# Forming three of five weight sums by an accumulating DMA in a fused attention and FFN kernel

### What does this kernel compute?

```python
def _attn_ref(q, k, v):                     # 2 x 8 heads, 576 x 64
    scores = scale * np.matmul(q, k.transpose(0, 1, 3, 2))
    kth = np.partition(scores, -32, axis=-1)[..., -32:-31]
    scores = np.where(scores >= kth, scores, -1e9)
    attn = np.exp(scores - np.max(scores, axis=-1, keepdims=True))
    attn = attn / (np.sum(attn, axis=-1, keepdims=True) + 1e-09)
    return np.matmul(attn, v)

def _moe_ref(x, w_in, w_out, alpha):        # 1152 tokens, 512 -> 2048 -> 512
    h = x @ w_in
    g = np.maximum(h, 0.0) + alpha * np.minimum(h, 0.0)
    return g @ w_out

def _moe2_ref(x, w_a, w_b, w_out):          # 1152 tokens, 512 -> 1536 -> 512
    a = x @ w_a
    b = x @ w_b
    return (a * b) @ w_out
```

### What was edited?

The sums for products 1, 6 and 7 (w11+w22, w11+w12, w21+w22) move to neighbouring slots 2, 1 and 0 of q_sum. SyncE loads their first terms from DRAM into these slots with three transfers of 128 KB (w22, w11, w11 for slots 0, 1, 2). When they have landed, GpSimd issues one transfer of 384 KB that adds the second terms, which lie one after another in DRAM (w21, w12, w22), onto them. GpSimd itself forms the two differences, for products 3 and 4. ScalarE waits for both. The raw blocks are still loaded whole. The waits for the buffer go from GpSimd to SyncE, where the first terms' loads are placed among the other loads.

```diff
--- before.py
+++ after.py
@@ -42,7 +42,7 @@
 UNITS += [(f, cb) for f in range(4, FC2 - 2) for cb in range(2)]
 UNITS += [(FC2 - 2, 0), (FC2 - 1, 0), (FC2 - 2, 1), (FC2 - 1, 1)]
 M_ORDER = (3, 2, 1, 5, 4, 6, 7)
-Q_SLOT = {1: 0, 3: 1, 4: 2, 6: 3, 7: 4, 2: 5, 5: 6}
+Q_SLOT = {7: 0, 6: 1, 1: 2, 3: 3, 4: 4, 2: 5, 5: 6}
 SUM_ORDER = ((2, 1, 5, 6, 7), (5, 2, 1, 6, 7))
 PART_ORDER = ((3, 4, 2, 1, 5, 6, 7), (3, 5, 4, 2, 1, 6, 7))
 RAWS, WOS, QS = 3, 4, 3
@@ -188,6 +188,8 @@
         olo_done = sem("olo_done")
         wohi_done = sem("wohi_done")
         wolo_done = sem("wolo_done")
+        q_first = [sem(f"q_first{s}") for s in range(QS)]
+        q_added = [sem(f"q_added{s}") for s in range(QS)]
         q_summed = sem("q_summed")
         qhi_done = sem("qhi_done")
         qlo_done = sem("qlo_done")
@@ -344,8 +346,7 @@
 
             raw = w_raw[f % RAWS]
             w11, w21, w12, w22 = raw[:, 0, 0:2, :], raw[:, 0, 2:4, :], raw[:, 1, 0:2, :], raw[:, 1, 2:4, :]
-            return {1: (w11, w22, ALU.add), 3: (w12, w22, ALU.subtract), 4: (w21, w11, ALU.subtract),
-                    6: (w11, w12, ALU.add), 7: (w21, w22, ALU.add)}[m]
+            return {3: (w12, w22, ALU.subtract), 4: (w21, w11, ALU.subtract)}[m]
 
         def cols_of(u):
             cb = UNITS[u][1]
@@ -418,6 +419,18 @@
                 if f >= RAWS:
                     sp.wait_ge(qlo_done, f - RAWS + 1)
                 sp.dma_start(w_raw[f % RAWS][:, :, :, :], w_ab[f]).then_inc(raw_in[f % RAWS], 16)
+
+            def load_first_terms(f):
+                if f < 2:
+                    sp.wait_ge(down_done, LAST_SEQ - 2 + f)
+                elif f < QS:
+                    sp.wait_ge(u_full, up_use(LAST_SEQ) + 1)
+                else:
+                    sp.wait_ge(product_done, 7 * unit_of(f - QS, 1) + 7)
+                w11, w22 = w_ab[f, :, 0, 0:2, :], w_ab[f, :, 1, 2:4, :]
+                sp.dma_start(q_sum[f % QS][:, Q_SLOT[7], :, :], w22).then_inc(q_first[f % QS], 16)
+                sp.dma_start(q_sum[f % QS][:, Q_SLOT[6], :, :], w11).then_inc(q_first[f % QS], 16)
+                sp.dma_start(q_sum[f % QS][:, Q_SLOT[1], :, :], w11).then_inc(q_first[f % QS], 16)
 
             def load_wo(f):
                 if f >= WOS:
@@ -466,21 +479,30 @@
             load_raw(0)
             sp.wait_ge(slope_done, LAST_SEQ - 1)
             load_raw(1)
+            load_first_terms(0)
+            load_first_terms(1)
             sp.wait_ge(u_full, up_use(LAST_SEQ) + 1)
             load_raw(2)
+            load_first_terms(2)
             load_wo(0)
             sp.wait_ge(slope_done, LAST_SEQ + 1)
             load_wo(1)
             sp.wait_ge(down_done, LAST_SEQ + 1)
             load_wo(2)
             load_wo(3)
-            for f in range(RAWS, RAWS + 4):
+            for f in range(RAWS, RAWS + 3):
                 load_raw(f)
+            load_first_terms(3)
+            load_first_terms(4)
+            load_raw(RAWS + 3)
+            load_first_terms(5)
             for f in range(WOS, FC2, 2):
                 load_wo(f)
                 load_wo(f + 1)
-                for n in range(f + 3, min(f + 5, FC2)):
-                    load_raw(n)
+                for n in range(f + 3, min(f + 5, FC2 + 1)):
+                    if n < FC2:
+                        load_raw(n)
+                    load_first_terms(n - 1)
             for t in range(TILES):
                 sp.wait_ge(o_added, TILES * (GROUPS - 1) + t + 1)
                 sp.dma_start(out[t * P:(t + 1) * P, :], o_sb[:, t, :]).then_inc(stored, 16)
@@ -597,14 +619,12 @@
                 nc.gpsimd.tensor_tensor(y_sum[1][:, m - 1, :, :], one, two, sign).then_inc(y_summed_late, 1)
 
             def sums_of_q(f):
+                pool.wait_ge(q_first[f % QS], 48 * (f // QS + 1))
+                added = q_sum[f % QS][:, 0:3, :, :].rearrange("p m k n -> p (m k n)")
+                rest = w_ab[f].rearrange("p c k n -> p (c k n)")[:, 2 * P:8 * P]
+                nc.gpsimd.dma_start(added, rest, accum_op=ALU.add).then_inc(q_added[f % QS], 16)
                 pool.wait_ge(raw_in[f % RAWS], 16 * (f // RAWS + 1))
-                if f < 2:
-                    pool.wait_ge(down_done, LAST_SEQ - 2 + f)
-                elif f < QS:
-                    pool.wait_ge(u_full, up_use(LAST_SEQ) + 1)
-                else:
-                    pool.wait_ge(product_done, 7 * unit_of(f - QS, 1) + 7)
-                for m in (1, 3, 4, 6, 7):
+                for m in (3, 4):
                     one, two, sign = w_terms(f, m)
                     last = nc.gpsimd.tensor_tensor(q_sum[f % QS][:, Q_SLOT[m], :, :], one, two, sign)
                 last.then_inc(q_summed, 1)
@@ -896,6 +916,7 @@
 
             def hi_of_q(f):
                 act.wait_ge(q_summed, f + 1)
+                act.wait_ge(q_added[f % QS], 16 * (f // QS + 1))
                 nc.scalar.activation(q_hi[f % QS][:, 0:5, :, :], q_sum[f % QS][:, 0:5, :, :], ACT.Copy)
                 nc.scalar.activation(q_hi[f % QS][:, 5:7, :, :], w_pure(f), ACT.Copy).then_inc(qhi_done, 1)
 
```

### What does the profiler show before the change?

One profiled execution on the slowest core, in us unless ns is written; L12 is line 12 of the kernel. 1 busy time (PEld: TensorE's weight loads), 2 busy tenths in 40 slices (PEclk: granted clock), 3 DMA queues, 4 the chain that ended last, 5 costly groups with the idle time before them and its releaser, 6 DMA issues.

```text
span 636.3 us, 11677 instructions
## 1 busy us (share of the span) xinstructions
PE 595.8 (94%) x4332; PEld 492.9 (77%) x4332; DVE 513.2 (81%) x1004; ACT 365.6 (57%) x666; POOL 314.5 (49%) x337
## 2 busy tenths in 40 slices
PE   8686699999999999999998999979998999999997
PEld 6564576676788877887777878779887999999896
DVE  6999999999999999999999227786556656666544
ACT  3899676687887787877676625452441333332220
POOL 0036244428677544545545521863864564657331
PEclk9998799999999999999999999999999999999999
DMA  8999482332223412234231142130021121201003
GB/s 281 359 397 386 148 302 59 102 116 85 61 80 115 142 46 82 69 106 133 80 113 42 38 116 67 66 133 1 0 67 34 34 67 35 66 1 34 2 0 149
DMA packets 32679, 67.07 MB, mean 105 GB/s; under 512 B 2800, under 2 KB 10992, under 8 KB 32496
## 3 DMA queue, kind: packets, MB, share of 16 engines
q1 hardware_dynamic: 32480, 66.27, 31.6%
q10 hardware_dynamic: 144, 0.07, 0.0%
HBM read 52.69 MB, written 13.63 MB: 104 GB/s over the span
## 4 chain that ended last, share of the span: by engine, by line
DVE 56%; PE 35%; issue 4%; POOL 3%; ACT 1%; DMA 1%; SPq 0%; DVEq 0%; POOLq 0%
DVE top L984 26%; DVE work L992 24%; PE ps L1464 6%; PE ps L1465 6%; PE ps L1466 6%; PE ps L1483 4%; PE ps L1484 4%; PE ps L1485 4%; POOL q_sum L609 1%; DVE q_lo L1060 1%; PE ps L1331 1%; DVE top L1008 1%; DMA yT<-y_dram 1%; PE ps L1333 1%; PE ps L1332 1%
## 5 line engine op out<-in xcount | busy, mean ns | idle before, releaser
L984 DVE MAX8 top<-work 128x8 f32<-128x576 f32 x210 | 149.2, 758 | 0.0
L1464 PE MATMUL ps<-y_hi,q_hi 128*128 128x256 f32 (+1 forms) x336 | 100.7, 300 | 7.9 <-DVE q_lo L1060 3.9
L914 ACT ACTIVATE m_sb<-ps 128x256 f32<-128x256 f32 (+1 forms) x72 | 29.2, 410 | 132.5 <-PE ps L1466 132.4
L992 DVE MATCH_REPLACE8 work<-top,work 128x576 f32<-128x576 f32 x140 | 103.7, 753 | 0.0
L1465 PE MATMUL ps<-y_lo,q_hi 128*128 128x256 f32 (+1 forms) x336 | 100.0, 298 | 0.0
L1466 PE MATMUL ps<-y_hi,q_lo 128*128 128x256 f32 (+1 forms) x336 | 100.0, 298 | 0.0
L1464 PEld LDWEIGHTS ps<-y_hi,q_hi 128*128 128x128 f32 x336 | 64.4, 192 | 10.3 <-DVE q_lo L1060 5.2
L685 ACT ACTIVATE p_sb<-s_sb,ends 128x576 f32<-128x576 f32 x72 | 55.9, 779 | 25.6 <-POOL span L516 25.6
L609 POOL TENSOR_TENSOR q_sum<-w_ends 128x256 f32<-128x256 f32 x60 | 57.3, 985 | 20.5 <-PE ps L1333 20.1
L513 POOL TENSOR_SCALAR ends<-top 128x4 f32<-128x4 f32 x36 | 7.1, 197 | 120.7 <-DVE top L984 105.6
L1079 DVE TENSOR_TENSOR m_sb<-ps,m_sb 128x256 f32<-128x256 f32 (+1 forms) x24 | 11.0, 457 | 67.4 <-PE ps L1466 54.2
(11 more groups left out here) (125 smaller groups left out, 1613.6 us busy)
## 6 DMA issues: line engine op xcount, KB each, us to landing
v_sb<-in_v SPq DMA_DIRECT2D x36, 320.0 KB, 2.9
s_dram<-keep_sb SPq DMA_DIRECT2D x16, 576.0 KB, 6.2
s_sb<-s_dram SPq DMA_DIRECT2D x16, 576.0 KB, 4.1
k_sb<-in_kT SPq DMA_DIRECT2D x23, 288.0 KB, 3.1
w_ends<-in_w_ab SPq DMA_DIRECT2D x12, 512.0 KB, 3.5
win_raw<-in_w_in SPq DMA_DIRECT2D x4, 1024.0 KB, 8.6
wout_raw<-in_w_out SPq DMA_DIRECT2D x4, 1024.0 KB, 9.9
wo_sum<-in_w_o SPq DMA_DIRECT2D x12, 256.0 KB, 2.9
```

What stands on the lines that cost most here:

```text
L984: largest = nc.vector.max(top32[:, pair.par, c, 8 * r:8 * r + 8], work[:, c, :] if r else s_sb[:, pair.slot, c, :])
L992: nc.vector.match_replace(work[:, c, :], top32[:, pair.par, c, 8 * r:8 * r + 8], work[:, c, :] if r else s_sb[:, pair.slot, c, :], -3.0e38)\
L1464: nc.tensor.matmul(place, w_hi, t_hi, start=opens and k == 0, stop=False, skip_group_check=True)
```

### What were the times without the change?

| | before |
|---|---|
| measured, median of 3 | 638.83 us (638.80 to 639.42) |
| the profiled execution's own time | 638.24 us |
| its span | 636.3 us |
| PE busy | 595.8 us (94%) |
| VectorE (DVE) busy | 513.2 us (81%) |
| ScalarE (ACT) busy | 365.6 us (57%) |
| GpSimd (POOL) busy | 314.5 us (49%) |
| the five sums of a chunk (L609), 12 x 5 instructions | 57.3 us, 985 ns each |
| mean granted clock of TensorE | 0.986 of full speed |

### What was expected?

The prediction took the path where the change first acts, chunk 0's handover with almost no slack, as the limit. Its sum was 4.0 - 1.2 = +2.8 us, giving 641.6 us, range 638.2 to 648.5.

### Faster or slower?

Run time went up by 1.3%.

The kernel with the change takes 647.42 us as a median of 4 runs (645.01 to 648.15), the kernel before 638.82 us (638.70 to 639.42): a ratio of 1.0126 with a 95% interval of 1.0099 to 1.0153. By the ratio that is 8 us slower, and 8.6 us lie between the medians. Run once more beside other experiments it gave 1.0127 (1.0108 to 1.0145).

A forecast was written before the change was run, and what follows sets the result against it.

The forecast's parts named there:

- high end: Top of the forecast range, 648.5 us, standing for an accumulating transfer of some 10 us.
- credit: Over the kernel: 1.2 us given back for VectorE beside a quieter GpSimd, earlier differences and fewer late PE waits.
- Chunk 0's rounding slips by 4.5 us: At the second block's start: loads, issue and accumulating transfer take 8.5 us against 3.97, so ScalarE rounds 4.5 us later.
- Slack takes 0.5 us of the slip: At chunk 0's handover: of the 4.5 us delay, existing slack absorbs about 0.5, leaving 4.0 us.
- The slip passes through program order: At chunk 0: ScalarE works in program order, so the parts of g come 4.5 us later too.
- A wait costs its own length: At chunk 0's handover: the delay counted as 4.0 us of loss, with no term for PE's clock.
- VectorE gains beside a quieter GpSimd: VectorE runs beside a quieter GpSimd and gives time back, inside the 1.2 us credit; no size of its own.
- Part of the 3.9 us of late waits is given back: Later chunks: PE's three waits for low parts, 3.9 us in all, vanish at most; counted within the 1.2 us credit.
- Chunks 1 and 2 hide behind chunk 0: Start of the second block: these chunks' transfers hide behind the 4.5 us delay of the first, adding no loss.

### Why was the prediction right in direction and short in size?

The prediction said slower, 641.6 us in a range of 638.2 to 648.5; it was 647.4. So direction and range were right, and the loss was 8.6 us where 2.8 had been forecast, three times as much. That the range still held it is in part luck: its high end stood for an accumulating transfer of some 10 us, chunk 0's took 4.9 to 5.3 us, and what filled the range was the clock, a slack that wasn't there and a credit that didn't come.

The main cause is that the new chain of first-term loads, accumulating transfer and rounding stands on the path at the start of the second block, where the buffers are released just in time. The rounding of chunk 0 came 4.4 us later than before (403.71 for 399.30 us). ScalarE stood 6.5 us instead of 2.1 before the rounding of chunk 0 with the parts of g behind it in its program, and PE 5.7 us instead of 0.65 before the low part of g. With chunk 0 alone formed by the transfer the kernel took 645.4 us, 0.92% more than before; with chunks 3 to 11 alone it took 640.0 us beside 639.6 for the kernel before, which is no difference that can be told.

Step by step:

- **Chunk 0's rounding slips by 4.5 us: right.** It was put together as 3.2 us of loads, 1 us of issue and 4.3 us of transfer, 8.5 us instead of 3.97. Measured were, in the two profiles, 3.7 and 4.2 us of loads and then 4.9 and 5.0 us with the issue inside, 8.6 and 9.3 us together and a slip of 4.4 and 5.1 us. The loads were put 0.5 to 1 us too short, and issue and transfer 0.3 to 0.4 us too long. By the Trainium skill (DMA: Bandwidth & Descriptors, Anatomy of one DMA — SWDGE (gpsimd) path), a GpSimd-issued transfer takes 2.0 us and its bytes at 436 GB/s, which makes an estimate of 2.9 us for 384 KB. Measured were, up to the start of the rounding, 3.7 us for a plain and 4.9 to 5.3 us for an accumulating one, so the measurement decides.
- **Slack takes 0.5 us of the slip: wrong.** PE already waited 0.65 us for the low part of g in the kernel before, and from ScalarE's rounding to PE each step started when the one ahead of it ended. So nothing was taken off: PE came back 5.0 and 5.5 us later, the slip and VectorE's 0.5 to 0.6 us of the step below.
- **The slip passes through program order: right.** With the parts of g put ahead of chunk 0's rounding and low parts, the changed kernel took 643.5 us (0.45% over before) though the transfer landed as late.
- **A wait costs its own length: the clock behind it was left out.** Behind the wait, PE ran at 0.50 of its clock for 2.9 us in one profile and 5.7 us in the other, where the kernel before had 1.00 throughout. That added 1.3 and 2.6 us.
- **VectorE gains beside a quieter GpSimd: wrong where it counted.** Over the kernel it did gain: the median of the 128x1280 subtraction, once for each of the twelve chunks, fell from 1.72 to 1.48 us, where nothing waited for it. But the low parts of chunk 0 took 2.34 + 1.48 = 3.82 us, against 0.69 + 2.03 = 2.72 us before. GpSimd was issuing the transfer of chunk 1 and forming its differences just then, and the first subtraction ended 0.55 us after the second difference (407.87 after 407.32 us). The next operation, the low part of g, did get shorter (0.68 for 1.22 us), so 0.6 us of the 1.1 were lost. This is the small part: with chunk 0 alone formed by the transfer the low parts took 0.69 and 1.49 us, and PE still waited 5.4 us for the low part of g.
- **Part of the 3.9 us of late waits is given back: wrong.** After the change they were 3.9 us still. In the kernel before, ScalarE had begun to round the three chunks' sums at 454.4, 474.7 and 582.1 us, and PE waited until 463.2, 482.3 and 597.8; the waits hung on the order of VectorE's work. With the low parts put ahead of the output additions in three units, the kernel before took 635.6 us, 0.61% less, and these waits fell to 1.3 us. The sum's credit of 1.2 us for a quieter GpSimd and these waits thus didn't come.
- **Chunks 1 and 2 hide behind chunk 0: right in the change, but not because they are cheap.** In the changed kernel ScalarE didn't wait for either transfer. With these two alone formed by the transfer the kernel took 643.3 us, 0.56% over before, and with chunk 0's transfer moved to an earlier place it took 643.6 us. So moving chunk 0 alone out of the way takes back about half of the loss and leaves the kernel slower than before.

So the sum should have been about 5.0 to 5.5 us for PE's later restart and 1.3 to 2.6 us for the clock, 6.3 to 8.1 us together; measured were 8 to 8.6 us between medians, and 6.8 and 10.1 us between the profiles' spans. Of the 2.0 us by which the second span goes beyond its sum, 1.4 are low clock behind a wait of 2.2 us at 490 us, which both kernels have, and which most profiles, but not that of the kernel before, show with it. The rest of 0.5 to 0.6 us in both wasn't settled.

Would a plain transfer have done? With the addition left out of it the kernel took 643.0 us, 0.51% over before. So more than half of the loss goes with the addition inside the transfer, though only 1.2 to 1.8 us of that are seen at chunk 0, and the series of two transfers without it still costs 3.4 us.

### What carries over to other kernels?

Work moved from an engine to a chain of transfers must be priced where its result is first needed, not by the engine's busy time: GpSimd was busy 26 us less here, and the kernel became 8 us slower. Where a buffer is released just in time, ask whether the data can be prepared elsewhere before the release, and what stands behind the waiting instruction in program order; add to a new wait of PE the time at the low clock behind it (1.3 to 2.6 us here). And before an engine is relieved, look at whose work ends the waits, and in which order it is done: moving the low parts of three chunks ahead on VectorE gave 0.6%, and relieving GpSimd in chunks 3 to 11 nothing that can be told.

### What did the runs show of the hardware that was not expected?

- An accumulating DRAM-to-SBUF transfer of 384 KB took 4.9 to 5.3 us from issue to use and a plain one 3.7 us, in the same place, and its issue 0.85 to 1.04 us of GpSimd's time against 0.55 to 0.75. The Trainium skill (Collectives: The Full Stack, The bandwidth ceiling: the fold count and why AG ≠ RS ≠ AR) says of the ReduceScatter of a ring of cores, whose additions are made in the transfers too, that it is slower for the second source read and not for the addition. The difference of 1.2 to 1.5 us would fit that, but this is another kind of transfer, and no run here separates the two.
- Beside other loads the accumulating transfer took 7.3 to 8.8 us from issue to use. With the loads of w_o and the next raw blocks held back it took 5.7 us for chunk 2, and 6.9 us for chunk 1, beside which other loads still ran.
- VectorE's subtraction over 128x512 took 0.69 us when it ran undisturbed and 2.27 to 2.34 us in the changed kernel, where GpSimd was issuing an accumulating transfer and then forming two differences. In the kernel with the plain transfer it ran beside an issue, too, ahead of the differences, and took 0.69 us; the 128x1280 one behind it took 2.11 us beside the differences, and 1.48 us undisturbed. The Trainium skill (GPSIMD Engine Reference, 8. Key points) says that GpSimd shares its SBUF interfaces with VectorE, with contention for instructions with two SBUF inputs; the 1.48 and 2.11 us agree. The 2.3 us follow the differences and not the transfer's issue: in the six longest cases of all profiles (1.42 to 2.34 us, each behind an accumulating issue) the subtraction ended 0.55 to 0.56 us after GpSimd's second difference (407.87 after 407.32 us in the rows of the changed kernel), and in three of them it had started after the issue was over. Beside GpSimd's five sums in the kernel before it ended in the same way 0.55 us after the one sum that was running when it started (411.06 after 410.51 us), and so took 1.15 us. It looks held by GpSimd's running operation; why by both differences behind an accumulating issue isn't shown.
- The low clock behind two waits of nearly the same length (5.7 and 6.3 us) lasted 2.9 us from PE's restart in one execution and 5.7 us in the other, of the same kernel. Behind a wait of 2.2 us that twelve profiles share, nine have a stretch at 0.50 and three stay at 1.00, and PE's next piece of work is 1.4 us longer in the nine.
